# Attention of a three-part kernel regrouped by pairs of heads, with one vector operation for copy and column maximum and other engine orders

## The chip, the cores and the metric

The program runs on one core of a Trainium2 chip. The metric is device time in microseconds (us) of one execution, everything included, from the first instruction to the end of the last store. Smaller is better.

## The reference

Three stages follow one another. B = 8 batches, H = 8 heads, S = 512 tokens, 32 state rows, D = 64, all in float32.

```python
# 1. attention between tokens x (B,H,S,D) and state (B,H,32,D), both ways
scores = scale * x @ state^T ; a = softmax over the 32 states ; xread = a @ state
scores2 = scale * state @ x^T ; a2 = softmax over the 512 tokens ; sread = a2 @ x
rows = concat([xread, sread]) laid out as (4352, 512)
# 2. mixture of experts, the best expert per row (8 experts, 512 -> 1024 -> 512)
logits = normalised(rows) @ normalised(emb)^T / tau
out[r] = gate[r] * (relu(rows[r] @ w1[e]) @ w2[e])
# 3. dense MLP 512 -> 2048 -> 512
h = x @ w_in ; g = h * clip(h + 3, 0, 6) / 6 ; out = g @ w_out
```

## The kernel before

**Attention.** The work of the first stage is cut into 16 groups: batch `b` and quad `q` (four of the eight heads), group number g = 2b + q. Four heads have 4 x 32 = 128 state rows, so a group fills 128 partitions. The four heads stand in two chunks of two heads, 128 rows of `xT` each; the transposed state `stT` is block diagonal with 128 columns per chunk, and the two chunks are added up in PSUM bank 0 (`scores`, L513). The second product there (L519) makes the scores' share in the router logits. The state for the reads (`bd`) is block diagonal over four heads: 256 columns, 4 columns of ones for the softmax sums, 32 for the logits, 292 together.

**Order on each engine** is written by hand, one queue per engine, with semaphores between them; the loop runs over batches and holds two groups.

- TensorE: `scores` of the next group, `turn_weights` of this group (eight transposes, column weights L527 into bank 3, row weights L533 into bank 2), `turn_scores` of the next (L541), then `reads` of this group: row reads (L550, four products of 292 columns) and column reads (L554, four of 256 columns, added up in bank 3).
- ScalarE: `softmax_inputs` copies the scores from PSUM (L813), `turned_weights` copies both turned weights (L818, L820), `exponentials` (L827, L830), `squares` of the finished rows (L838, four with an accumulator read each).
- VectorE: `shifts` (copy of the logit share L1018, column maximum L1020 from the copied scores, its scaling L1022, row maximum L1025, subtraction L1027), `rows_out` (L1035 to L1042), `state_rows` (sum of logit shares L1053 or L1055 and L1058, L1061, L1063, and the four scalings L1068 of 32 x 64 that bring the state reads out of the diagonal blocks of bank 3).
- SyncE (`group`, `store`): loads of a group's scores and values, then the stores of the group two back. A load waits until the buffer of the group two back is free.
- GpSimd: loads 512 KB of expert weights per chunk and splits it into two parts (L438 and L397); `load_early` takes one chunk per group, 16 in all for the first two experts. It loads 13 during attention, the rest behind it.

**Between the stages** the rows' logits give a routing table (L1105 to L1174), and TensorE counts and sorts with small matmuls (L602, L606, L610, L618). Then GpSimd gathers 41 tiles of 128 rows by expert (L451); the first two go straight to `xs`, the others by way of `x_slots`. It then writes the sorted list (L457) and splits the weights of the later experts when the weights before them are done with (`split_set`).

**The experts** run 41 tiles: `turn_x` (L634), `first_products` (L646, 24 matmuls), `turn_hidden` (L670), `second_products` (L677, 24 matmuls). The dense MLP follows (L760, L774).

Of the kernel before, what the change touches and what calls it, by code (L numbers as in the profile page):

```python
# [31 lines left out]
ALU = mybir.AluOpType  # L32
# [16 lines left out]
QO = QC + HQ  # L49
QW = QO + HQ * E  # L50
# [6 lines left out]
BOTH = 12  # L57
SETS = E + HALF
SCALE = 1.0 / float(np.sqrt(D))
WORK = 10146  # L60
LAST = SLOT_TILES - 1
# [8 lines left out]
def program(nc, xT_in, x_in, st_in, stT_in, embT_in, tau_in, w1_in, w2_in, win_in, wout_in, out):  # L70
# [5 lines left out]
    with ExitStack() as ctx:  # L76
# [50 lines left out]
        stT = [a(2, P) for _ in range(2)]  # L127
# [9 lines left out]
        rmax, rsum, rrec = a(TPB * HQ), a(TPB, HQ), a(TPB, HQ)  # L137
        lgq, lgs = a(TPB * HQ, E), a(TPB, E)
        cmx, cmax, csum, csg, crec = a(2), a(2), a(2), a(2), a(2)
        sr = [a(D) for _ in range(2)]  # L140
# [34 lines left out]
        token_p = sb("token_p", [P, 1])  # L175
        emb_bd = sb("emb_bd", [P, KD, HQ * E])
# [29 lines left out]

        def f32(ap):
            return ap.bitcast(F32)
# [21 lines left out]
        col_top = sem("col_top")  # L230
# [60 lines left out]
        def _(sp):  # L291
# [3 lines left out]
            def store(b, q):  # L295

                g = 2 * b + q
                sp.wait_ge(xq_copied, g + 1)
                sp.dma_start(x_rows_b[b][:, :, q * QC:(q + 1) * QC] if isinstance(b, int) else
                             x_rows_b[bass.ds(b, 1), :, :, q * QC:(q + 1) * QC].rearrange("a p t c -> (a p) t c"),  # L300
                             xq[q]).then_inc(x_stored[q], 16)
                sp.wait_ge(sr_copied, 4 * (g + 1))
                dst = s_rows_b[b] if isinstance(b, int) else s_rows_b[bass.ds(b, 1)].rearrange("a h s d -> (a h) s d")
                sp.dma_start(dst[q * HQ:(q + 1) * HQ], sr[q]).then_inc(x_stored[q], 16)

            def group(b, q, earlier):
                g = 2 * b + q

                wait_count(sp, pe_se, g - 1)
                src = xT_in[bass.ds(b, 1), 2 * q:2 * q + 2].rearrange("a k p s -> (a p) k s")  # L310
                sp.dma_start(xT[q], src).then_inc(a_loaded[q], 16)
                sp.dma_start(stT[q], stT_in[bass.ds(b, 1), q:q + 1].rearrange("a c p k s -> (a c p) k s"))\
                  .then_inc(a_loaded[q], 16)
                wait_count(sp, pe_sr, g - 1)
                sp.dma_start(xtok[q], x_in_b[bass.ds(b, 1), :, :, q * QC:(q + 1) * QC].rearrange("a p t c -> (a p) t c"))\
                  .then_inc(b_loaded[q], 16)
                sp.dma_start(bd[q][:, 0:QO], st_in[bass.ds(b, 1), q:q + 1].rearrange("a c p n -> (a c p) n"))\
                  .then_inc(b_loaded[q], 16)
                if earlier:
                    store(b - 1, q)  # L320

            for q in range(2):
                group(0, q, False)
            with sp.Fori(1, B) as b:
                for q in range(2):
                    group(b, q, True)


            for q in range(2):
                sp.wait_ge(x_stored[q], 2 * 16 * (B - 1))  # L330
            sp.wait_ge(w_ready, BOTH)
# [3 lines left out]
            for q in range(2):  # L335

                sp.wait_ge(sr_copied, 4 * (2 * B - 1 + q))
                for h in range(HQ):
                    c0 = q * QC + h * D
                    sp.dma_start(r_x[last:P, 1, c0:c0 + D], sr[q][h * NS:(h + 1) * NS, :]).then_inc(st_last, 16)  # L340
                store(B - 1, q)
# [12 lines left out]
        def _(pool):  # L354
# [64 lines left out]
            def early_buffer(n):  # L419
                return n % 2 if n < BOTH else 0  # L420

            def load_early(n):
                pool.wait_ge(pe_xr, min(n + 1, 2 * B))
                earlier = [k for k in range(n) if early_buffer(k) == early_buffer(n)]
                if earlier:
                    pool.wait_ge(w_ready, earlier[-1] + 1)
                load_raw(pool, n // CHUNKS, n % CHUNKS, raw_ring[early_buffer(n)], raw_early[early_buffer(n)])

            load_early(0)
            for n in range(2 * CHUNKS):  # L430
                if n < BOTH:
                    load_early(n + 1)
                slot, c = n // CHUNKS, n % CHUNKS
                whole = raw_ring[early_buffer(n)]
                uses = len([k for k in range(n + 1) if early_buffer(k) == early_buffer(n)])
                pool.wait_ge(raw_early[early_buffer(n)], 16 * uses)
                at = slot * WSLOT + c * RAW + (W1H if c < KD else W2H - KD * RAW)
                pool.tensor_copy(W[:, at:at + RAW], whole).then_inc(hi_made, 1)  # L438
                pool.wait_ge(hi_made, n + 1)
                lo_part(slot, c, whole)  # L440
                if BOTH <= n < 2 * CHUNKS - 1:
                    load_early(n + 1)

            pool.wait_ge(tokens_listed, 1)
            for q in range(2):
                pool.wait_ge(x_stored[q], 2 * 16 * B)
            for j in range(SLOT_TILES):
                first = 0 if j % 4 >= 2 else 1
                if j // 4 > first:
                    pool.wait_ge(slots_stored[j % 4], 16 * (j // 4 - first))  # L450
                pool.indirect_dma_start(xs[j] if j < 2 else gat[j % 4], None, x_rows,  # L451
                                        bass.IndirectOffsetOnAxis(ap=slot_token[:, j:j + 1], axis=0))\
                    .then_inc(xs_first[j] if j < 2 else gathered[j % 4], 16)

# [51 lines left out]
        def _(pe):  # L506

            def scores(b, q):
# [3 lines left out]
                for p in range(2):  # L512
                    mm = pe.matmul(PS[:, 0, :], stT[q][:, p], xT[q][:, p], start=(p == 0), stop=(p == 1))  # L513
# [4 lines left out]
                for p in range(2):  # L518
                    mm = pe.matmul(PS[:, 1, 0:HQ * E], stT[q][:, p], emb_bd[:, 2 * q + p], start=(p == 0), stop=(p == 1))  # L519
                mm.then_inc(pe_se, 1)  # L520

            def turn_weights(b, q):
                g = 2 * b + q
                pe.wait_ge(col_exp, g + 1)
                wait_count(pe, sr_copied, 4 * g)
                for t in range(TPB):
                    mm = pe.transpose(PS[:, 3, t * P:(t + 1) * P], col_e[:, t * P:(t + 1) * P], ident[:])  # L527
                mm.then_inc(pe_e2t, 1)
                pe.wait_ge(row_exp, g + 1)
                wait_count(pe, e1t_copied, g)  # L530
# [3 lines left out]
                mm.then_inc(pe_e1t, 1)  # L534

# [8 lines left out]
            def reads(b, q):  # L544
# [4 lines left out]
                for t in range(TPB):  # L549
                    mm = pe.matmul(PS[:, 4 + t, 0:QW], row_aT[:, t * P:(t + 1) * P], bd[q], start=True, stop=True)  # L550
                mm.then_inc(pe_xr, 1)
                pe.wait_ge(e2t_copied, g + 1)
                for t in range(TPB):
                    mm = pe.matmul(PS[:, 3, 0:QC], col_eT[:, t * P:(t + 1) * P], xtok[q][:, t],  # L554
                                   start=(t == 0), stop=(t == TPB - 1))
# [8 lines left out]
            mm.then_inc(emb_norms, 1)  # L564
            scores(0, 0)
            turn_scores(0, 0)
            scores(0, 1)
            turn_weights(0, 0)
            turn_scores(0, 1)
            reads(0, 0)  # L570
            with pe.Fori(1, B) as b:
                scores(b, 0)
                turn_weights(b - 1, 1)
                turn_scores(b, 0)
                reads(b - 1, 1)
                scores(b, 1)
                turn_weights(b, 0)
                turn_scores(b, 1)
                reads(b, 0)
            turn_weights(B - 1, 1)  # L580
# [113 lines left out]

            pe.wait_ge(tables_made, 2)
# [106 lines left out]
        def _(act):  # L802
# [5 lines left out]
            def softmax_inputs(b, q):  # L808
                g = 2 * b + q
                act.wait_ge(pe_st, g + 1)  # L810
                wait_count(act, col_max, g)
                wait_count(act, col_exp, g)
                act.activation(st_sb, PS[:, 0, :], ACT.Copy).then_inc(st_copied, 1)  # L813

            def turned_weights(b, q):
                g = 2 * b + q
                act.wait_ge(pe_e2t, g + 1)
                act.activation(col_eT, PS[:, 3, :], ACT.Copy).then_inc(e2t_copied, 1)  # L818
                act.wait_ge(pe_e1t, g + 1)
                act.activation(row_aT, PS[:, 2, :], ACT.Copy).then_inc(e1t_copied, 1)  # L820

            def exponentials(b, q):
# [6 lines left out]
                act.wait_ge(row_shifted, g + 1)  # L829
                act.activation(row_e, row_e, ACT.Exp, scale=SCALE).then_inc(row_exp, 1)  # L830

            def squares(b, q):
                g = 2 * b + q
                act.wait_ge(xq_copied, g + 1)
                for t in range(TPB):
# [4 lines left out]

            softmax_inputs(0, 0)
            exponentials(0, 0)
            softmax_inputs(0, 1)
            turned_weights(0, 0)
            exponentials(0, 1)
            squares(0, 0)
            with act.Fori(1, B) as b:
                softmax_inputs(b, 0)
                turned_weights(b - 1, 1)
                exponentials(b, 0)  # L850
# [464 lines left out]
```

## Time and profile before

| | |
|---|---|
| Median of 3 runs | 1459.33 us (1457.16 to 1460.54) |
| Profiled execution, time | 1456.15 us |
| Profiled execution, span | 1454.4 us |
| TensorE busy | 1371.9 us, 94% |
| VectorE, ScalarE, GpSimd busy | 39%, 22%, 29% |
| Attention: first row reads (g = 0) to last (g = 15) | 15.86 to 153.22 us |
| First product of the experts | 193.52 us |

The span is what the profiler sees, first to last instruction. TensorE's weight loads (PEld) are listed apart from its matmuls (PE). A float32 product shows as two matmul records and two weight loads, so four products of 292 columns are "x8". A matmul record's end is modelled and reaches past the start of the next one, so lengths of TensorE's work are taken from one start to the next start.

### The profile page before, as it was taken

The page shows a single profiled execution, that of the slowest core. Times are in us where ns is not written, and L with a number is a line of the kernel's source. Part 1 is how long each engine was busy: PE and PEld are TensorE (multiplying, and loading weights), DVE is VectorE, ACT ScalarE, POOL GpSimd, SP SyncE. Part 2 cuts the span into 40 slices and gives each one's busy share as a digit, 9 for nine tenths or more (in the row PEclk, how much of TensorE's full clock was granted, in tenths as well). Part 3 has the DMA queues.
Part 4 walks back from the last instruction along what each step waited for, and adds up shares of the span by engine and source line. Part 5 has one row for each costly group of instructions (what it writes and reads, how often), then busy time and mean ns, then how long its engine had stood idle before and what let it go on. Part 6 is the DMA issues. An engine that isn't in the chain of part 4 may idle for free. (4 is left out here: it accounts for less than half of the span.)

```text
span 1454.4 us, 19882 instructions
## 1 busy us (share of the span) xinstructions
PE 1371.9 (94%) x6421; PEld 1120.4 (77%) x6422; DVE 571.0 (39%) x1005; ACT 313.3 (22%) x643; POOL 422.1 (29%) x348
## 2 busy tenths in 40 slices
PE   7888479999999999997999999999999999999996
PEld 5566358888888888885888878888788887888886
DVE  6777522222222222225444444344444444443443
ACT  4555312222222222223111111111111111111111
POOL 2445244653488351767202020020200202001010
PEclk9999779999999999998999999999999999999999
DMA  6778278822355332534101010010100101001000
GB/s 217 251 259 256 88 212 284 249 46 101 102 175 184 111 114 87 178 130 140 29 0 59 1 58 0 0 58 0 58 0 0 58 0 58 0 2 42 1 29 15
DMA packets 71964, 132.67 MB, mean 91 GB/s; under 512 B 10528, under 2 KB 31072, under 8 KB 71936
## 3 DMA queue, kind: packets, MB, share of 16 engines
q1 hardware_dynamic: 48208, 74.25, 15.3%
q0 software_dynamic: 12208, 37.08, 8.3%
q10 hardware_dynamic: 11520, 20.98, 4.7%
q8 instruction: 17, 0.28, 0.1%
q14 instruction: 11, 0.09, 0.0%
HBM read 93.36 MB, written 38.85 MB: 91 GB/s over the span
## 5 line engine op out<-in xcount | busy, mean ns | idle before, releaser
L774 PE MATMUL PS<-weights,operands 128*128 128x512 f32 x1632 | 397.0, 392 | 2.8 <-DVE operands L1226 2.8
L760 PE MATMUL PS<-operands,weights 128*128 128x512 f32 (+1 forms) x1728 | 395.5, 379 | 0.0
L760 PEld LDWEIGHTS PS<-operands,weights 128*128 128x128 f32 x1728 | 315.2, 189 | 61.5
L774 PEld LDWEIGHTS PS<-weights,operands 128*128 128x128 f32 x1632 | 303.6, 188 | 68.3 <-DVE operands L1226 3.6
L478 POOL DMA_INDIRECT out<-work,sorted_words x34 | 33.4, 983 | 678.1 <-ACT work L967 670.4
L961 ACT ACTIVATE operands<-work 128x512 fp32r<-128x512 f32 (+1 forms) x144 | 87.7, 609 | 635.4 <-DVE work L1220 635.4
L646 PE MATMUL PS<-weights,operands 128*128 x888 | 216.1, 400 | 3.3 <-DVE operands L1180 3.3
L1218 DVE TENSOR_SCALAR work<-PS 128x512 f32<-128x512 f32 (+1 forms) x144 | 95.3, 662 | 314.2 <-PE PS L760 314.2
L677 PE MATMUL PS<-weights,operands 128*128 x888 | 212.1, 395 | 0.9 <-DVE operands L1191 0.9
L646 PEld LDWEIGHTS PS<-weights,operands 128*128 128x128 f32 x888 | 166.8, 191 | 38.3 <-issue 3.9
L677 PEld LDWEIGHTS PS<-weights,operands 128*128 128x128 f32 x888 | 164.0, 188 | 34.4 <-issue 1.2
L1226 DVE TENSOR_TENSOR operands<-work,operands 128x512 fp32r<-128x512 f32 (+1 forms) x144 | 97.0, 674 | 103.8 <-ACT operands L961 103.8
L397 POOL TENSOR_TENSOR weights<-raw_weights,weights 128x1024 fp32r<-128x1024 f32 x48 | 114.1, 2376 | 3.9
L1180 DVE TENSOR_TENSOR operands<-PS,operands 128x512 fp32r<-128x512 f32 x41 | 28.4, 692 | 219.2 <-ACT operands L902 219.2
L1220 DVE SCALAR_TENSOR_TENSOR work<-work,PS 128x512 f32<-128x512 f32 (+1 forms) x144 | 94.8, 658 | 4.9
L896 ACT ACTIVATE work<-PS 128x512 f32<-128x512 f32 x82 | 44.6, 598 | 186.0 <-PE PS L646 186.0
L909 ACT ACTIVATE operands<-PS 128x512 fp32r<-128x512 f32 x82 | 44.7, 597 | 180.3 <-PE PS L670 174.0
L1186 DVE COPY work<-PS 128x512 f32<-128x512 f32 x41 | 28.3, 691 | 134.2 <-PE PS L677 133.6
L404 POOL CAST weights<-raw_weights 128x1024 fp32r<-128x1024 f32 x32 | 34.2, 1070 | 149.7 <-POOLq L411 119.0
L397 POOL TENSOR_TENSOR weights<-work,weights 128x1024 fp32r<-128x1024 f32 x32 | 64.2, 2008 | 2.6
L1191 DVE TENSOR_TENSOR operands<-PS,operands 128x512 fp32r<-128x512 f32 x82 | 52.9, 686 | 17.1 <-ACT operands L909 17.1
L451 POOL DMA_INDIRECT work<-x_rows,slot_token x41 | 39.1, 954 | 70.0 <-DMA x_slots<-work 43.4
(160 smaller groups left out, 892.2 us busy)
## 6 DMA issues: line engine op xcount, KB each, us to landing
raw_weights<-in_w SPq DMA_DIRECT2D x24, 512.0 KB, 3.4
work<-in_w SPq DMA_DIRECT2D x24, 512.0 KB, 3.4
y_slots<-work ACTq DMA_DIRECT2D x41, 256.0 KB, 2.2
x_slots<-work SPq DMA_DIRECT2D x39, 256.0 KB, 4.0
work<-x_slots ACTq DMA_DIRECT2D x39, 256.0 KB, 2.8
work<-in_xT SPq DMA_DIRECT2D x16, 512.0 KB, 4.1
work<-in_x SPq DMA_DIRECT2D x16, 512.0 KB, 4.8
raw_weights<-in_w POOLq DMA_DIRECT2D x16, 512.0 KB, 3.8
```

The costliest lines, as they stand in the source:

```text
L397: pool.tensor_tensor(W[:, at + lo:at + lo + RAW], whole, f32(W[:, at + hi:at + hi + RAW]), ALU.subtract).then_inc(w_ready, 1)
L646: return pe.matmul(PS[:, 1 + n, :], x[:, k], W[:, bass.ds(off + (w + k * FE + n * 512), 512)], start=(k == 0 and x is xTh and w == W1H), s ...
L677: return pe.matmul(PS[:, 5, :], h[:, k], W[:, bass.ds(off + (w + k * DM), 512)], start=(k == 0 and h is hTh and w == W2H), stop=(k == KE - ...
L760: mm = pe.matmul(PS[:, up_bank(s, f), 0:n], W[:, c0:c0 + P], y[k][:, 0:n], start=(k == 0 and y is yTh and w == W1H), stop=(k == KD - 1 and ...
L774: mm = pe.matmul(PS[:, 4 + t, :], g[f % 2][:, t * P:(t + 1) * P], W[:, c0:c0 + DM], start=(f == 0 and g is gh and w == W2H), stop=(f == 15 ...
L896: act.activation(hid[:, n * 512:(n + 1) * 512], PS[:, 1 + n, :], ACT.Relu).then_inc(relu_done, 1)
L909: act.activation(ops[:, 1024 + n * 512:1536 + n * 512], PS[:, 3 + n, :], ACT.Copy)\
L961: act.activation(gh[f % 2][:, 0:n], hact[f % 2][:, 0:n], ACT.Copy).then_inc(gh_made, 1)
L1191: dve.tensor_tensor(ops[:, 2048 + n * 512:2560 + n * 512], PS[:, 3 + n, :], f32(ops[:, 1024 + n * 512:1536 + n * 512]), ALU.subtract)\
L1218: dve.tensor_scalar(clip[f % 2][:, 0:n], h, 3.0, 0.0, ALU.add, ALU.max).then_inc(clip_done, 1)
L1220: dve.scalar_tensor_tensor(out=hact[f % 2][:, 0:n], in0=clip[f % 2][:, 0:n], scalar=6.0, in1=h, op0=ALU.min, op1=ALU.mult).then_inc(act_do ...
L1226: dve.tensor_tensor(gl[f % 2][:, 0:n], hact[f % 2][:, 0:n], f32(gh[f % 2][:, 0:n]), ALU.subtract)\
```

## The change

- A product works on a pair of heads. The two chunks of `scores` write 64 columns of the array each, to partitions 0 to 63 and 64 to 127, and are no longer added. Row reads take 64 rows and 146 columns (`QW` = 128 + 2 + 16) per pair, into different banks; column reads write 64 partitions and 128 columns per pair. State tables in memory have half the bytes.
- `tensor_tensor_reduce` on VectorE reads the scores from PSUM, writes `st_sb` and the column maximum. ScalarE's copy L813 and the reduction L1020 go.
- The state reads now stand in one block, so one scaling of 128 x 128 takes the place of the four L1068. The big product of `rows_out` (L1039) is two.
- The turned weights share bank 2: row weights are turned first, column weights only behind the row reads.
- Other orders on ScalarE, VectorE and SyncE. Loads are issued one group further ahead. The state is stored with four transfers.
- GpSimd takes 8 weight chunks during attention, one in two groups. The other 8 are split between the gathers of the rows, six gathers ahead.
- 18, 8 and 16 matmuls (bfloat16, 256 columns) whose result nobody reads stand in front of the first expert products (`spare`).

```diff
 scores(b, q):
-    mm = pe.matmul(PS[:, 0, :], stT[q][:, p], xT[q][:, p], start=(p == 0), stop=(p == 1))
+    mm = pe.matmul(PS[two_heads(p), 0, :], stT[q][:, p], xT[q][:, p], start=True, stop=True)
...
+def turn_row_weights(b, q):            # waits row_exp(g), e2t_copied(g-1); 4 transposes to bank 2
+def turn_col_weights(b, q):
+    g = 2 * b + q
+    pe.wait_ge(col_exp, g + 1)
+    pe.wait_ge(e1t_copied, g + 1)
+    for t in range(TPB):
+        mm = pe.transpose(PS[:, 2, t * P:(t + 1) * P], col_e[:, t * P:(t + 1) * P], ident[:])
+    mm.then_inc(pe_e2t, 1)
...
 row_reads:
-    mm = pe.matmul(PS[:, 4 + t, 0:QW], row_aT[:, t * P:(t + 1) * P], bd[q], start=True, stop=True)
+    for p in range(2):
+        mm = pe.matmul(xr[:, p, t, 0:QW], row_aT[two_heads(p), t * P:(t + 1) * P], bd[q][two_heads(p), :],
+                       start=True, stop=True)
 col_reads:
+    wait_count(pe, sr_copied, g)
-    mm = pe.matmul(PS[:, 3, 0:QC], col_eT[:, t * P:(t + 1) * P], xtok[q][:, t],
+    mm = pe.matmul(PS[two_heads(p), 3, 0:PAIR], col_eT[:, t * P + p * D:t * P + (p + 1) * D],
+                   xtok[q][:, t, heads], start=(t == 0), stop=(t == TPB - 1), skip_group_check=True)
...
+def reads(b, q):                       # TensorE
+    row_reads(b, q)
+    turn_col_weights(b, q)
+    col_reads(b, q)
+def group(b, q, next_b):               # TensorE
+    scores(next_b, 1 - q)
+    turn_row_weights(b, q)
+    turn_scores(next_b, 1 - q)
+    reads(b, q)
...
+spare(18)
 pe.wait_ge(tables_made, 2)
 turn_x(0, 0)
+spare(8)
 first_products(0)
 turn_x(1, 1)
 turn_hidden(0)
+spare(16)
 first_products(1)
...
+def group(b, q, next_b, squared):      # ScalarE
+    copy_row_weights(b, q)
+    col_exponentials(next_b, 1 - q)    # waits col_max(next) and, as before, pe_e2t of the group before it
+    squares(squared, 1 - q, (0, 1))
+    copy_col_weights(b, q)
+    squares(squared, 1 - q, (2,))
+    row_exponentials(next_b, 1 - q)
+    squares(squared, 1 - q, (3,))
...
+dve.tensor_tensor_reduce(out=st_sb, in0=PS[:, 0, :], in1=one[:].to_broadcast((P, S)), scale=1.0,
+                         scalar=-3e38, op0=ALU.mult, op1=ALU.max, accum_out=cmx[:, q:q + 1])
-    for h in range(HQ):
-        dve.tensor_scalar(sr[q][pr, :], PS[pr, 3, h * D:(h + 1) * D], crec[pr, q:q + 1], None, ALU.mult)
+    dve.tensor_scalar(sr[q], PS[:, 3, 0:PAIR], crec[:, q:q + 1], None, ALU.mult)
...
+def group(b, q, earlier, read):        # VectorE
+    col_shifts(b, q)
+    state_rows(earlier, q)
+    row_shifts(b, q)
+    rows_out(read, 1 - q)
...
+ahead = 6                              # GpSimd, behind attention
+for j in range(ahead): gather_x(j)
+for n in range(2): load_early(CHUNKS + n)
+for n in range(CHUNKS):
+    gather_x(ahead + n)
+    split_early(CHUNKS + n)
+    ...load_early(CHUNKS + n + 2)
```

## Rows read from the trace of the kernel before

**Rows 1.** The page: the span.
```profile
span 1454.4 us, 19882 instructions
```

**Rows 2.** Stretches: length, busy time per engine (instructions), TensorE clock, DMA share, GB/s.
```profile
16.00:153.00 137.00, 114.42 (x528) 82.50 (x528) 99.82 (x244) 74.39 (x209) 58.60 (x45) 0.99 0.77 247
```

**Rows 3.** Timeline of TensorE, row reads of g = 0, 8, 9, 10, 14, 15.
```profile
15.86 2.21 PE L550 MATMUL PS<-work 128*128 128x292 f32 x8 [0.39 <-ACT work L820]
...
91.36 2.21 PE L550 MATMUL PS<-work 128*128 128x292 f32 x8 [0.35 <-issue]
99.72 2.21 PE L550 MATMUL PS<-work 128*128 128x292 f32 x8 [0.37 <-issue]
109.79 2.21 PE L550 MATMUL PS<-work 128*128 128x292 f32 x8 [0.35 <-issue]
...
144.94 2.21 PE L550 MATMUL PS<-work 128*128 128x292 f32 x8 [0.35 <-issue]
153.22 2.21 PE L550 MATMUL PS<-work 128*128 128x292 f32 x8 [0.78 <-issue]
```

**Rows 4.** Timeline 85.6 to 97 us, all engines.
```profile
85.52 2.35 POOL L397 TENSOR_TENSOR weights<-raw_weights,weights 128x1024 fp32r<-128x1024 f32 x1
85.87 2.04 DVE L1058 TENSOR_TENSOR logits<-logits,work 128x32 f32 x1 [0.15 <-DVE work L1055]
...
87.29 0.42 ACT L838 ACTIVATE sq_scratch<-work 128x256 bf16<-128x256 f32 x1
...
87.71 0.58 ACT L813 ACTIVATE work<-PS 128x512 f32<-128x512 f32 x1
...
89.48 0.66 PE L527 MATMUL PS<-ident,work 128*128 128x128 f32 x4 [1.47 <-DVE work L1068]
...
89.68 0.69 DVE L1020 TENSOR_REDUCE work<-work 128x1 f32<-128x512 f32 x1
...
91.15 0.72 ACT L827 ACTIVATE work<-work 128x512 f32<-128x512 f32 x1
...
93.40 1.89 PE L554 MATMUL PS<-work 128*128 128x256 f32 x8
...
95.13 1.88 PE L513 MATMUL PS<-work 128*128 128x512 f32 x4
...
96.85 0.53 PE L519 MATMUL PS<-emb_bd,work 128*128 128x32 f32 x4
```

**Rows 5.** Timeline, weight loads of transposes at 90 us; small matmuls of the routing stage.
```profile
89.87 0.47 PEld L533 LDWEIGHTS PS<-ident,work 128*128 128x128 f32 x4
90.31 0.47 PEld L541 LDWEIGHTS PS<-ident,work 128*128 128x128 f32 x4
...
172.24 0.10 PEld L610 LDWEIGHTS PS<-counts_mask,work 16*128 16x128 bf16 x1 [0.45 <-issue]
...
184.67 1.16 PEld L618 LDWEIGHTS PS<-work 128*128 128x128 bf16 x17 [1.18 <-DVE work L1151]
```

**Rows 6.** Stretches of 2 us, columns as in Rows 2.
```profile
52.00:54.00 2.00, 2.00 (x9) 1.64 (x8) 0.58 (x2) 1.74 (x4) 0.00 (x0) 0.50 0.61 177
...
158.00:160.00 2.00, 0.00 (x0) 0.00 (x0) 1.66 (x8) 1.94 (x9) 0.00 (x0) 1.00 0.50 188
160.00:162.00 2.00, 1.41 (x8) 1.41 (x8) 0.00 (x0) 1.97 (x4) 1.84 (x2) 0.70 0.04 8
```

**Rows 7.** Timeline of TensorE: turn of tile 0; first products of tiles 0, 1, 5.
```profile
190.49 1.09 PE L634 MATMUL PS<-ident,work 128*128 128x128 f32 x4 [4.47 <-DMA work<-x_rows,slot_token]
...
193.52 7.98 PE L646 MATMUL PS<-weights,operands 128*128 x24 [1.94 <-DVE operands L1180]
...
204.65 7.31 PE L646 MATMUL PS<-weights,operands 128*128 x24 [1.31 <-DVE operands L1180]
...
255.36 5.74 PE L646 MATMUL PS<-weights,operands 128*128 x24
```

**Rows 8.** Timeline of GpSimd: its first weight split behind gathers and list.
```profile
347.40 1.03 POOL L404 CAST weights<-raw_weights 128x1024 fp32r<-128x1024 f32 x1 [23.16 <-POOLq L411]
```

More of the change, by code:

```diff
@@ L48 @@
 QC = HQ * D
-QO = QC + HQ
-QW = QO + HQ * E
+PAIR = 2 * D
+QO = PAIR + 2
+QW = QO + 2 * E
 HALF = FM // FE
@@ L126, in program @@
         xT = [a(2, S) for _ in range(2)]
-        stT = [a(2, P) for _ in range(2)]
+        stT = [a(2, PAIR // 2) for _ in range(2)]
         xtok = [a(TPB, QC) for _ in range(2)]
@@ L136, in program @@
         xq = [a(TPB, QC) for _ in range(2)]
-        rmax, rsum, rrec = a(TPB * HQ), a(TPB, HQ), a(TPB, HQ)
-        lgq, lgs = a(TPB * HQ, E), a(TPB, E)
+        rmax, rsum, rrec = a(TPB * HQ), a(2 * TPB, 2), a(2 * TPB, 2)
+        lgq, lgs = a(2, 2 * TPB, E), a(TPB, E)
         cmx, cmax, csum, csg, crec = a(2), a(2), a(2), a(2), a(2)
-        sr = [a(D) for _ in range(2)]
+        sr = [a(PAIR) for _ in range(2)]
         early = xq[1].rearrange("p t c -> p (t c)")
@@ L175, in program @@
         token_p = sb("token_p", [P, 1])
+        one = sb("one", [P, 1])
         emb_bd = sb("emb_bd", [P, KD, HQ * E])
@@ L306, in group @@
[L306 to L331, printed above, removed]
+            def load_scores(b, q, ahead=0):
+                wait_count(sp, pe_se, 2 * b + (2 * ahead + q - 1))
+                src = xT_in[ahead:][bass.ds(b, 1), 2 * q:2 * q + 2].rearrange("a k p s -> (a p) k s")
+                sp.dma_start(xT[q], src).then_inc(a_loaded[q], 16)
+                sp.dma_start(stT[q], stT_in[ahead:][bass.ds(b, 1), q:q + 1].rearrange("a c p k s -> (a c p) k s"))\
+                  .then_inc(a_loaded[q], 16)
@@ new lines, in store_state, with step @@
+            def store_state(b, q, ahead=0):
+                sp.wait_ge(sr_copied, 2 * b + (2 * ahead + q + 1))
+                for h in range(HQ):
+                    sp.dma_start(s_rows_b[ahead:][bass.ds(b, 1), q * HQ + h].rearrange("a s d -> (a s) d"), state_read(q, h))\
+                      .then_inc(x_stored[q], 16)
+            load_scores(0, 0)
+            load_values(0, 0)
+            load_scores(0, 1)
+            load_values(0, 1)
+            load_scores(1, 0)
+            def step(b, ahead):
+                load_scores(b, 1, ahead + 1)
+                if ahead:
+                    store_state(b, 1, ahead - 1)
+                load_values(b, 0, ahead + 1)
+                store_x(b, 0, ahead)
+                load_scores(b, 0, ahead + 2)
+                store_state(b, 0, ahead)
+                load_values(b, 1, ahead + 1)
+                store_x(b, 1, ahead)
@@ new lines, in _ @@
+            step(0, 0)
+            with sp.Fori(0, B - 3) as b:
+                step(b, 1)
+            load_scores(B - 1, 1)
+            store_state(B - 3, 1)
+            load_values(B - 1, 0)
+            store_x(B - 2, 0)
+            store_state(B - 2, 0)
+            load_values(B - 1, 1)
+            store_x(B - 2, 1)
+            store_state(B - 2, 1)
+            store_x(B - 1, 0)
+            sp.wait_ge(x_stored[0], STORES * (B - 1) + 16)
+            sp.wait_ge(x_stored[1], STORES * (B - 1))
@@ L417, in split_set, with split_early, gather_x @@
                 split_part(n_set, slot, range(KD, CHUNKS))
-            def early_buffer(n):
-                return n % 2 if n < BOTH else 0
             def load_early(n):
[L423 to L427, printed above, removed]
+                load_raw(pool, n // CHUNKS, n % CHUNKS, raw_ring[n % 2], raw_early[n % 2])
+            def split_early(n):
+                slot, c = n // CHUNKS, n % CHUNKS
+                pool.wait_ge(raw_early[n % 2], 16 * (n // 2 + 1))
+                at = slot * WSLOT + c * RAW + (W1H if c < KD else W2H - KD * RAW)
+                pool.tensor_copy(W[:, at:at + RAW], raw_ring[n % 2]).then_inc(hi_made, 1)
+                pool.wait_ge(hi_made, n + 1)
+                lo_part(slot, c, raw_ring[n % 2])
             load_early(0)
-            for n in range(2 * CHUNKS):
-                if n < BOTH:
+            for n in range(CHUNKS):
+                if n + 1 < CHUNKS:
+                    pool.wait_ge(pe_xr, 2 * n + 1)
+                    wait_count(pool, w_ready, n)
                     load_early(n + 1)
[L433 to L442, printed above, removed]
+                split_early(n)
             pool.wait_ge(tokens_listed, 1)
             for q in range(2):
-                pool.wait_ge(x_stored[q], 2 * 16 * B)
-            for j in range(SLOT_TILES):
+                pool.wait_ge(x_stored[q], STORES * B)
+            def gather_x(j):
                 first = 0 if j % 4 >= 2 else 1
@@ L453, in _ @@
                     .then_inc(xs_first[j] if j < 2 else gathered[j % 4], 16)
+            ahead = 6
+            for j in range(ahead):
+                gather_x(j)
+            for n in range(2):
+                load_early(CHUNKS + n)
+            for n in range(CHUNKS):
+                gather_x(ahead + n)
+                split_early(CHUNKS + n)
+                if n + 2 < CHUNKS:
+                    pool.wait_ge(w_ready, CHUNKS + n + 1)
+                    load_early(CHUNKS + n + 2)
+            for j in range(ahead + CHUNKS, SLOT_TILES):
+                gather_x(j)
             pool.wait_ge(tokens_sorted, 1)
@@ L518, in scores @@
                 for p in range(2):
-                    mm = pe.matmul(PS[:, 1, 0:HQ * E], stT[q][:, p], emb_bd[:, 2 * q + p], start=(p == 0), stop=(p == 1))
+                    mm = pe.matmul(PS[two_heads(p), 1, 0:2 * E], stT[q][:, p], emb_bd[:, 2 * q + p, p * 2 * E:(p + 1) * 2 * E],
+                                   start=True, stop=True)
                 mm.then_inc(pe_se, 1)
-            def turn_weights(b, q):
+            def turn_row_weights(b, q):
                 g = 2 * b + q
[L524 to L528, printed above, removed]
                 pe.wait_ge(row_exp, g + 1)
-                wait_count(pe, e1t_copied, g)
+                wait_count(pe, e2t_copied, g)
                 rows = row_e.rearrange("p (t h) s -> p t (h s)", t=TPB)
@@ L542, in turn_scores, with row_reads @@
                 mm.then_inc(pe_sn, 1)
-            def reads(b, q):
+            def row_reads(b, q):
                 g = 2 * b + q
@@ L564, in _ @@
             mm.then_inc(emb_norms, 1)
+            def reads(b, q):
[7 more added lines that the diff above has]
+                reads(b, q)
             scores(0, 0)
             turn_scores(0, 0)
[L567 to L570, printed above, removed]
+            group(0, 0, 0)
             with pe.Fori(1, B) as b:
[L572 to L580, printed above, removed]
+                group(b - 1, 1, b)
+                group(b, 0, b)
+            turn_row_weights(B - 1, 1)
             reads(B - 1, 1)
@@ L693, in second_products, with spare @@
                             unused().then_inc(tiles_done, 1)
+            def spare(count):
+                for _ in range(count):
+                    pe.matmul(PS[:, 7, 0:256], ones_bf[:], counts_mask[:, 0].rearrange("p t e -> p (t e)")[:, 0:256],
+                              start=True, stop=True)
+            spare(18)
             pe.wait_ge(tables_made, 2)
             turn_x(0, 0)
+            spare(8)
             first_products(0)
@@ L828, in exponentials, with row_exponentials, squares @@
                                accum_out=csum[:, q:q + 1]).then_inc(col_exp, 1)
-                act.wait_ge(row_shifted, g + 1)
+            def row_exponentials(b, q):
+                act.wait_ge(row_shifted, 2 * b + q + 1)
                 act.activation(row_e, row_e, ACT.Exp, scale=SCALE).then_inc(row_exp, 1)
-            def squares(b, q):
+            def squares(b, q, tiles):
                 g = 2 * b + q
                 act.wait_ge(xq_copied, g + 1)
-                for t in range(TPB):
+                for t in tiles:
                     n = 4 * b + t
@@ L839, in squares @@
                                    accum_out=sumsq[:, bass.ds(n, 1), q]).then_inc(sq_done, 1)
[L841 to L846, printed above, removed]
[L847 to L857 removed]
+            def group(b, q, next_b, squared):
+                copy_row_weights(b, q)
+                col_exponentials(next_b, 1 - q)
+                if squared is not None:
+                    squares(squared, 1 - q, (0, 1))
+                copy_col_weights(b, q)
+                if squared is not None:
+                    squares(squared, 1 - q, (2,))
+                row_exponentials(next_b, 1 - q)
+                if squared is not None:
+                    squares(squared, 1 - q, (3,))
+            col_exponentials(0, 0)
+            row_exponentials(0, 0)
+            group(0, 0, 0, None)
+            with act.Fori(1, B) as b:
+                group(b - 1, 1, b, b - 1)
+                group(b, 0, b, b - 1)
+            copy_row_weights(B - 1, 1)
+            squares(B - 1, 0, (0, 1))
+            copy_col_weights(B - 1, 1)
+            squares(B - 1, 0, (2, 3))
+            squares(B - 1, 1, range(TPB))
             def state_tile(t):
```

138 lines of the change are left out of this document (75 added, 63 removed).

## The prediction

> **What bounds the kernel now.** I read the span first [rows 1], then stretches, the timeline of TensorE, and the timelines of the others at one group. From 193.5 us on come the experts' and the MLP's products, which the diff leaves alone. So the change can act in two places: attention, and the first expert tiles.
>
> In attention no engine is full: over 137 us TensorE is busy 114.4, VectorE 99.8, ScalarE 74.4, the DMA engines 0.77 [rows 2]. The distance between row reads is the time of a group, and it has two values: 8.36 us (91.36 to 99.72) and 10.07 us (99.72 to 109.79) [rows 3]. Over 14 groups it is (144.94 - 15.86) / 14 = 9.22 us, the last is 8.28. The long groups hold L1058, a sum of 32 columns that takes 2.04 us because it ends only with GpSimd's L397, begun at 85.52 for 2.35 us; the turn L527 then stands 1.47 us for VectorE [rows 4]. The short groups are nearly TensorE's own work: column reads 1.73 us (93.40 to 95.13), scores 1.72 (95.13 to 96.85), then L519 and transposes at 0.44 us for four [rows 4, 5].
>
> **What the change removes.** ScalarE's copy (0.58 us), L1020 (0.69) and three of four scalings go, and VectorE's stall on L397 becomes rare, since GpSimd splits a chunk in every second group only. The DMA work falls by about a sixth: half of a 512 KB chunk and half of the 258 KB of state tables, 385 KB, out of 2.3 MB a group. All this takes VectorE and DMA off the path. The saving is capped by what then ends last.
>
> **What ends last then.** Column weights are turned behind the row reads. ScalarE's exponential of the next column weights must wait for that turn (one buffer), and ScalarE's queue holds this exponential and two squares ahead of the copy of the turned column weights. TensorE's column reads wait for the copy, and behind them in its queue stand the next scores. So the work is one ring, TensorE to ScalarE to TensorE to VectorE to TensorE. From one row reads to the next, in us:
>
> 1. Row reads, 16 records of 146 columns with 128 stationary columns. L550 needs 2.04 (91.36 to 93.40) for the same columns [rows 3, 4]. The two pairs use disjoint halves of the array and different banks. If they run side by side, half remains and one record more, 1.1. A full weight load paces at 0.11 (four from 89.87 to 90.31 [rows 5]), 16 of them 1.76. I take 1.76 between 1.1 and 2.04.
> 2. Turn of the column weights until ScalarE starts: 0.66 as L527 [rows 4] and a hand-over: 0.70.
> 3. Exponential about 0.75 to the next start (0.72 busy, an accumulator read behind it), one square 0.65, the last 0.42 (87.29 to 87.71), copy 0.60 [rows 4]: 2.42. Hand-over 0.1.
> 4. Column reads: 1.73 without overlap; side by side 0.91; matmuls have been issued with their loads at 1.16 / 17 = 0.07 [rows 5], 16 of them 1.1. I take 1.1.
> 5. Scores: four records of 0.43. Side by side three remain, 1.28, else 1.72. The logit share and its end 0.5 to 0.62. I take 1.78, at most 2.34.
> 6. VectorE: logit copy 0.22, the new operation. The trace has no such operation; a reduction over the same 512 columns takes 0.69 [rows 4], and it also writes them. I take 0.69, up to 0.9 if reading out the maximum costs extra. With hand-over: 1.01.
> 7. Turn of the scores 0.43.
> 8. Change of the shape of the array. The one load with another number of rows than the matmul ahead started only after 0.45 idle [rows 5], though loads of one shape run ahead. I take 0.2 for each of the two changes in the open (into and out of the row reads), 0.4; between 0 and 0.9. The Trainium skill, page "TensorEngine Tiling (Array Packing)", section "Key Properties", says the same, that a change of the tiling mode drains TensorE. By that rule the drain comes at each switch, which speaks against this change; by rows alone the sum holds it already.
>
> Sum: 1.76 + 0.70 + 2.42 + 0.10 + 1.10 + 1.78 + 1.01 + 0.43 + 0.40 = 9.70 us, against 9.22. The gap that the new order opens (terms 2 and 3, some 3 us without a product) eats what the pairs save. Over 14 groups: +6.7 us. The last ring has no scores: about 7.9 against 8.28, -0.4. VectorE does not bound it: its own work there, 99.8 us over 15 groups, becomes about 5.7 us a group. Transfers have more than a group of lead, and SyncE's three additional stores a group are issue time beside the ring.
>
> **The clock.** In attention it fell to half once, about 52 us, after VectorE's stall [rows 6]; it also fell after the idle 158 to 160. The new gap of term 3 recurs in every group and is as long as the latter with four transposes in it, so I expect more falls. One fall and return cost 7.31 - 5.74 = 1.57 us in expert tile 1 [rows 7]. I take 4 further falls with 1.3 in the open, +5, between 0 and 14 (+22).
>
> **First expert tiles.** Tiles 0 and 1 ran at the low clock for part: 7.98 and 7.31 against 5.74 us, together 3.8 [rows 7]. The `spare` matmuls are put where TensorE waits for the gather and for the splits; 18 at the low clock are 18 x 0.213 = 3.8 us, in a wait of 4.47 [rows 7]. The 16 at the end can overshoot by 0.3. I take -3.5; between -3.8 and +2 (if the clock does not rise).
>
> **GpSimd's moved splits.** Eight times about 3.4 = 27 us move behind attention, in gaps of the gathers. The cover is the 23.16 us that GpSimd stands idle before its next split [rows 8], plus those gaps; the second expert's weights are due only when the first expert's tiles end, about 347 us. I take 0; uncovered it would be at most 27 - 23 = 4 us.
>
> **Sum:** 6.7 - 0.4 + 5 - 3.5 = +7.8 on the profiled execution of 1456.15 us (span 1454.4 and 1.75 around it). The median of the runs is 3.2 higher. Forecast: 1459.3 + 7.8 = 1467 us.
>
> **Rivals.**
>
> *The pairs overlap fully and the clock holds (faster).* The place is TensorE: terms 1, 4 and 5 become 1.1, 0.91 and 1.68, the changes of shape 0.2 in all, so 8.55 us a group: -9.4 over 14, -0.9 in the last, -3.5 at the experts, +2 for falls: 1447.5 us. For it speak the weight loads that run beside matmuls all through the trace; against it, that no row shows two products at a time. It decides from 9.3 us a group downwards. The Trainium skill, "TensorE: Matmul & The Clock Gate", section "Part 3: Packing small matmuls — row/col tiling", says that matmuls on distinct row or column groups run at the same time, starting some 4 ns apart. By that rule this case is what to expect of the three terms, if it holds for float32 and small loads; it says nothing against terms 2 and 3.
>
> *The pairs do not overlap (the change doesn't do what it says).* Terms 1, 4 and 5 are 2.04, 1.73 and 2.34: 11.17 us a group, +27.3 over 14, -3.5, and +8 for falls: about 1491 us. For it: a half-wide product costs a record's whole time wherever one row of this trace shows it. Against it: disjoint halves.
>
> *The clock stays low for much of attention.* TensorE's 6 us of work in the ring double: +3 us or more a group, 1510 us. Against it: the scores and column reads give a dense stretch in each group.
>
> **How the numbers follow.** Forecast 0.40, full overlap 0.27, no overlap 0.28, low clock 0.05. The forecast's own range is 1459 to 1475. The range is 1447 to 1491: it reaches to both rivals, about 0.1 stays out at each end. A measurement here can tell 0.2%, 2.9 us. Faster: the 0.27 and 0.03 of the forecast; same: 0.12 of the forecast; slower: the rest, 0.58.
>
> **What would show it.** The distance between row reads (9.7; 8.5 or 11.2 for the rivals); ScalarE's copy of the column weights about 2.4 us behind the end of their turn, with TensorE idle there; the distance from column reads to scores (1.1 or 1.7); the granted clock in attention; 5.7 us for the first product of tile 0. The prediction is wrong if the ring's place is taken by another wait, such as a load that lands late, or if the exponential finds its turn already done.

## The result

| | before | after |
|---|---|---|
| Median | 1458.24 us (4 runs) | 1445.74 us (1444.81 to 1446.12, 4 runs) |
| Ratio after / before | | 0.9911, 95% interval 0.9894 to 0.9928 |
| Span of the profiled execution | 1454.4 us | 1443.1 us |

The change made the kernel 12.5 us faster. The forecast was 7.8 us slower, and the time lies 1.3 us below the range. The ring that the prediction described (TensorE to ScalarE to TensorE to VectorE to TensorE) is there; it turns faster than it was reckoned.

The page of after, the lines that answer to [rows 1] and to the table of engines:

```profile
span 1443.1 us, 20558 instructions
## 1 busy us (share of the span) xinstructions
PE 1346.1 (93%) x6719; PEld 1099.0 (76%) x6720; DVE 544.8 (38%) x990; ACT 299.9 (21%) x627; POOL 422.8 (29%) x348
```

The stretch of [rows 2] in after (length, busy time of PE, PEld, DVE, ACT, POOL, clock, DMA share, GB/s). TensorE has 23 us less work in it, VectorE 22 us less, the transfers are lighter, and the clock's mean fell from 0.99 to 0.90 (the last row reads now start at 143.00, so the stretch holds 10 us of the next stage):

```profile
16.00:153.00 137.00, 91.14 (x820) 64.43 (x818) 77.99 (x239) 67.60 (x210) 31.88 (x23) 0.90 0.68 212
```

One group at the high clock, from the row reads at 84.75 to the next at 92.76, timeline of TensorE (start, us, what, idle before and its releaser). It answers to [rows 4]; L600 are row reads, L582 the turn of the column weights, L611 column reads, L558 and L564 scores, L574 and L590 the other turns:

```profile
84.75 1.26 PE L600 MATMUL PS<-work 64*128 64x146 f32 x16
85.94 0.66 PE L582 MATMUL PS<-ident,work 128*128 128x128 f32 x4
89.08 1.09 PE L611 MATMUL PS<-work 128*64 128x128 f32 x16 [2.47 <-ACT work L885]
90.00 1.03 PE L558 MATMUL PS<-work 128*64 128x512 f32 x4
90.86 0.24 PE L564 MATMUL PS<-emb_bd,work 128*64 128x16 f32 x4
91.03 0.66 PE L574 MATMUL PS<-ident,work 128*128 128x128 f32 x4
92.17 0.66 PE L590 MATMUL PS<-ident,work 128*128 128x128 f32 x4 [0.48 <-DVE work L1100]
92.76 1.26 PE L600 MATMUL PS<-work 64*128 64x146 f32 x16
```

The same stretch on ScalarE: after the turn, the exponential L892, two squares L905, and only then the copy L885 that the column reads wait for:

```profile
86.69 0.72 ACT L892 ACTIVATE work<-work 128x512 f32<-128x512 f32 x1 [2.38 <-PE PS L582]
...
87.41 0.40 ACT L905 ACTIVATE sq_scratch<-work 128x256 bf16<-128x256 f32 x1
...
88.03 0.42 ACT L905 ACTIVATE sq_scratch<-work 128x256 bf16<-128x256 f32 x1
...
88.45 0.58 ACT L885 ACTIVATE work<-PS 128x512 f32<-128x512 f32 x1
```

Against that, the eight column-read products of half width take 0.92 us from start to start (89.08 to 90.00) and the scores 0.86. The new VectorE operation costs 0.68 and an accumulator read of 0.08:

```profile
91.43 0.68 DVE L1100 CUSTOM_DVE_ANT_0 work<-PS,one 128x512 f32<-128x512 f32 x1
...
92.03 0.08 DVE L1100 DVE_READ_ACCUMULATOR2_ANT work<- 128x1 f32 x1
```

The row reads of after that answer to [rows 3], g = 0, 8, 9, 10, 14, 15. From 84.75 on, groups alternate between 8.01 us (84.75 to 92.76) and 9.16 us (92.76 to 101.92):

```profile
16.66 1.26 PE L600 MATMUL PS<-work 64*128 64x146 f32 x16
...
84.75 1.26 PE L600 MATMUL PS<-work 64*128 64x146 f32 x16
...
92.76 1.26 PE L600 MATMUL PS<-work 64*128 64x146 f32 x16
...
101.92 1.26 PE L600 MATMUL PS<-work 64*128 64x146 f32 x16
...
136.26 1.26 PE L600 MATMUL PS<-work 64*128 64x146 f32 x16
...
143.00 1.26 PE L600 MATMUL PS<-work 64*128 64x146 f32 x16 [0.73 <-issue]
```

The long groups hold a fall of the clock from its high level (1.00) to the low one (0.50). It comes behind the gap of 2.57 us at 94.6 to 97.2 and lasts through scores and turns (columns as in [rows 6]):

```profile
96.00:98.00 2.00, 0.83 (x16) 0.83 (x18) 0.65 (x2) 1.87 (x7) 0.00 (x0) 1.00 0.71 244
98.00:100.00 2.00, 2.00 (x15) 0.91 (x12) 0.00 (x0) 0.43 (x3) 0.00 (x0) 0.59 0.17 36
100.00:102.00 2.00, 1.98 (x10) 1.34 (x10) 1.73 (x9) 0.60 (x1) 0.00 (x0) 0.56 1.04 347
```

And the first expert products, which answer to [rows 7], tiles 0, 1 and 2:

```profile
183.49 5.71 PE L706 MATMUL PS<-weights,operands 128*128 x24 [1.06 <-DVE operands L1271]
...
193.34 5.73 PE L706 MATMUL PS<-weights,operands 128*128 x24
...
205.62 5.74 PE L706 MATMUL PS<-weights,operands 128*128 x24
```

**Where the time came from**, profile against profile: until the first row reads +0.8 us (16.66 for 15.86); 14 groups 119.60 for 129.08, -9.5; the last one 6.74 for 8.28, -1.5; from there to the first product of tile 0 40.49 for 40.30, +0.2; tiles 0 and 1, from there to the first product of tile 2, 22.13 for 25.00, -2.9. That is -12.9 us. Later the passage from the experts to the MLP gives back 1.7 us, for there the clock stood lower in this execution (second product at 637.62 to the first L843 at 671.62, 34.0 us; before 32.3). The whole is -11.3; the medians differ by 12.5.

### The profile page after: what moved, and what is told of

Read it like the earlier page. It is cut to its first block and busy times, and to the rows that moved or that the text cites. A ratio compares the mean times of both kernels' runs of the same rounds, so it can differ in the third digit from the quotient of the medians.

```text
span 1443.1 us, 20558 instructions
## 1 busy us (share of the span) xinstructions
PE 1346.1 (93%) x6719; PEld 1099.0 (76%) x6720; DVE 544.8 (38%) x990; ACT 299.9 (21%) x627; POOL 422.8 (29%) x348
## 5 line engine op out<-in xcount | busy, mean ns | idle before, releaser
L843 PE MATMUL PS<-weights,operands 128*128 128x512 f32 x1632 | 397.0, 391 | 3.0 <-DVE operands L1317 3.0
L843 PEld LDWEIGHTS PS<-weights,operands 128*128 128x128 f32 x1632 | 303.5, 188 | 68.7 <-DVE operands L1317 3.6
```

Of the source, the lines that this page charges most:

```text
L843: mm = pe.matmul(PS[:, 4 + t, :], g[f % 2][:, t * P:(t + 1) * P], W[:, c0:c0 + DM], start=(f == 0 and g is gh and w == W2H), stop=(f == 15 ...
```

## The experiments

All are compared with the kernel before, run beside them on the same chip (1457.6 to 1458.3 us); "the changed kernel" is the 1445.74 us of the result.

**1. ScalarE's order.**

```diff
 copy_row_weights(b, q)
+squares(squared, 1 - q, (0, 1, 2))
 col_exponentials(next_b, 1 - q)
-squares(squared, 1 - q, (0, 1))
 copy_col_weights(b, q)
-squares(squared, 1 - q, (2,))
 row_exponentials(next_b, 1 - q)
 squares(squared, 1 - q, (3,))
```

> The changed kernel with one order changed on ScalarE: three of the four squares stand ahead of the column exponential (where ScalarE waits some 2.4 us for the turn), the fourth behind the row exponential; the copy of the turned column weights comes directly behind the column exponential. Theory (the ring through ScalarE sets the group): the gap of TensorE before the column reads goes from 2.47 us to about 1.4, a group at the high clock from 8.01 us to 6.97, and with shorter gaps the clock falls less often; 15 groups give -15 us for the order and up to -8 for the clock: 1423 to 1431 us. Rival (VectorE, the transfers or a load that lands late end last, and the gap is only slack): the same as the changed kernel, 1446 us, with the wait moved to another place.

Measured: 1422.04 us, ratio 0.9748 (0.9731 to 0.9764), 23.7 us under the changed kernel and 1 us below the expected range. The gap before the column reads is 1.44 to 1.52 us, two groups take 14.03 us (79.98 to 94.01), and the clock is 1.00 in attention:

```profile
79.98 1.26 PE L600 MATMUL PS<-work 64*128 64x146 f32 x16
81.18 0.66 PE L582 MATMUL PS<-ident,work 128*128 128x128 f32 x4
83.35 1.09 PE L611 MATMUL PS<-work 128*64 128x128 f32 x16 [1.52 <-ACT work L885]
...
94.01 1.26 PE L600 MATMUL PS<-work 64*128 64x146 f32 x16
```

So the ring through ScalarE's queue set the time of a group, as the prediction's section on what ends last had it.

**2. Do the pairs run side by side?** The same records in another order, so that neighbours in TensorE's queue use the same half:

```diff
 row_reads, col_reads:
-for t in range(TPB):
-    for p in range(2):
+for p in range(2):
+    for t in range(TPB):
```

> The changed kernel with the loops over the pair and over the token block exchanged in the row and column reads: the same 16 + 16 records with the same columns, but neighbours in the queue use the same half of the array. Scores are left alone. Theory (the pairs gain because neighbours on different halves run side by side): row reads 1.19 -> 2.0 us, column reads 0.92 -> 1.7, a group +1.6 us, some +22 us over the changed kernel less what the clock gives back, 1460 to 1470 us, slower than before. Rival (a half product is cheap by itself, whatever its neighbour): 1446 us, row and column reads unchanged.

Measured: 1475.31 us, ratio 1.0108 (1.0085 to 1.0130), 29.6 us over the changed kernel, 5 us above the expected range and slower than before. The row reads take 1.80 us at the high clock (39.80 to 41.60) instead of 1.19, and their 16 weight loads 1.65 instead of 1.05; a group is 10.8 us on average ((168.09 - 16.62) / 14) instead of 8.54:

```profile
39.80 1.65 PEld L600 LDWEIGHTS PS<-work 64*128 64x128 f32 x16 [0.17 <-issue]
39.80 1.86 PE L600 MATMUL PS<-work 64*128 64x146 f32 x16
41.60 0.66 PE L582 MATMUL PS<-ident,work 128*128 128x128 f32 x4
44.72 2.24 PE L611 MATMUL PS<-work 128*64 128x128 f32 x13 [2.47 <-ACT work L885]
46.54 1.11 PE L558 MATMUL PS<-work 128*64 128x512 f32 x1
46.75 0.85 PE L611 MATMUL PS<-work 128*64 128x128 f32 x3
```

The work is the same and only its order differs, so running the halves of the reads side by side is worth these 29.6 us, the extra time at the low clock included (0.84 from 16 to 153 us against 0.90; the column reads shown ran partly at it). A half product is not cheap by itself: that rival expected no change. The Trainium skill, "TensorE: Matmul & The Clock Gate", section "Part 3: Packing small matmuls — row/col tiling", says that matmuls on distinct row or column groups run concurrently. By that rule the trace agrees, for float32: the row reads of 146 columns take 1.19 us for 1.80. The scores of 512 columns, whose order no run changed, take 0.86 (90.00 to 90.86) for 1.72 at full width [rows 4].

**3. The clock.**

```diff
 row_reads(b, q)
 turn_col_weights(b, q)
+for _ in range(8):
+    pe.matmul(PS[:, 0, 0:P], ident[:], ident[:], start=True, stop=True)
 col_reads(b, q)
```

> The changed kernel with 8 float32 products of ident with ident (128 columns, to bank 0, result unused) behind the turn of the column weights, in TensorE's gap. They take about 1.7 of the 2.47 us. Theory (the clock falls because of this gap, in every second group, at 1.15 us each): the granted clock in attention is 1.00, every group takes 8.0 us, 14 groups save 7.5 us: 1438 us. Rival (the falls come from the other light stretch or from low activity overall): falls stay, and at the low clock the filling is 3.4 us and longer than the gap, so 1450 us or more.

Measured: 1434.70 us, ratio 0.9838 (0.9822 to 0.9855), 11.0 us under the changed kernel. The granted clock is 1.00 and the 14 groups take 112.06 us (16.62 to 128.68), 7.5 less; 0.9 more came by the first expert product, the rest, some 2 us, up to and at the passage to the MLP. Work that nobody reads, put in TensorE's gap, makes the kernel faster:

```profile
16.00:140.00 124.00, 105.85 (x1064) 85.77 (x1061) 77.54 (x237) 63.98 (x201) 31.89 (x23) 1.00 0.73 230
```

**4. VectorE's stall in the kernel before.**

```diff
 state_rows, kernel before, odd groups:
-    dve.tensor_reduce(lgs, shares, ...) ; dve.tensor_tensor(lg, lg, lgs, ALU.add)   # ahead of
     for h in range(HQ): dve.tensor_scalar(sr[q][pr, :], ...)
+    dve.tensor_reduce(lgs, shares, ...) ; dve.tensor_tensor(lg, lg, lgs, ALU.add)   # behind
```

> The kernel before with one order changed on VectorE: in odd groups the reduction and the sum of the logit shares (L1055, L1058) stand behind the four scalings of the state reads instead of ahead of them. Theory (VectorE's stall on GpSimd's L397 is on the path of the long groups, 10.07 us): the scalings come 1.8 us earlier, the sum waits little or where nothing waits for it, long groups become 8.4 to 8.8 us, -9 to -11 us: 1447 to 1450 us. Rival (the load of the next scores ends last in the long groups anyway): its wait grows by what the stall loses, 1455 to 1458 us.

Measured: 1451.12 us, ratio 0.9945 (0.9928 to 0.9962), 7.2 us under the kernel before, where the first theory gave 9 to 11. The rival has the rest. Up to g = 14 the turn L527 stood 7.5 us in all for VectorE's scalings in the profile of before, and here it doesn't wait for them at all; the waits for the load of the next scores grew from 7.1 to 10.2 us in all. One of them:

```profile
93.60 1.98 PE L513 MATMUL PS<-work 128*128 128x512 f32 x4 [1.60 <-DMA work<-in_stateT]
```

So both the stall and the late loads stood in the old kernel's way, and the change removed both: over groups 1 to 14 of after no wait of TensorE for a load shows. Which of its parts removed the late loads (lighter tables, earlier issue, fewer weight chunks) no run tells.

**5. and 6. The turn ahead of the row reads, then both orders.**

```diff
 reads(b, q):
-    row_reads(b, q)
     turn_col_weights(b, q)
+    row_reads(b, q)
     col_reads(b, q)
```

> The changed kernel with one order changed on TensorE: the column weights are turned ahead of the row reads, not behind them. ScalarE's order (exponential, two squares, copy) stays. Theory (the ring turn, exponential, squares, copy, column reads sets the group, 8.01 us at the high clock): the row reads, 1.19 us, now run inside the gap, so a group takes about 6.8 us, and the gap left without products is 1.3 us, so the clock stays up; 14 groups save 14 x (8.54 - 6.85) = 24 us: about 1422 us. Rival (the state of the clock follows the low mean load of TensorE, not the one gap): the falls stay and give back 7 us: 1430 us.

Measured: 1417.84 us, ratio 0.9730 (0.9713 to 0.9747), 27.9 us under the changed kernel and 4 us below the expected 1422. A pair of groups takes 13.45 us (76.68 to 90.13), the clock is 1.00.

> Both orders: column weights turned ahead of the row reads, and on ScalarE one square ahead of the column exponential, the copy directly behind it, three squares behind the row exponential. The ring alone would take about 5.8 us a group. Theory: another resource ends last before that; the transfers of a group (2.0 MB) take 6.2 us at the 323 GB/s that the kernel before moved per full share, VectorE's work is 5.1 to 5.5 us. So 6.2 to 6.4 us a group, with waits of TensorE or VectorE for loads, 9 to 12 us under the squares order alone (1422): 1410 to 1413 us. Rival (the ring goes on deciding): 5.8 us, 1405 us. Rival (the ScalarE queue ends last, 5.1 us and waits): no gain over 1422.

Measured: 1407.86 us, ratio 0.9663 (0.9646 to 0.9681), 3.4% under the kernel before: the fastest that computes everything, 2 us below the expected range. Most groups take 5.7 us, so the ring goes on deciding in them, but single ones took 7.8 and 7.1 us, 6.0 on average. Over 30 us the DMA share is 1.00:

```profile
60.00:90.00 30.00, 25.32 (x274) 18.85 (x272) 26.19 (x80) 22.58 (x68) 8.29 (x7) 1.00 1.00 331
```

The expected 6.2 us from transfers was too much: at 331 GB/s 2.0 MB take 6.0, an estimate that happens to be the average. Experiment 7 tests it.

**7. What ends last in that kernel.**

```diff
 load_early(n), 2 <= n < CHUNKS:
-    load_raw(...)                                      # 512 KB
+    pool.dma_start(raw_ring[n % 2][:, 0:P], src[:, 0:P]).then_inc(raw_early[n % 2], 16)   # 64 KB
```

> The kernel with both orders (1407.9 us), and six of the eight weight chunks that are loaded during attention bring 64 KB instead of 512 KB; the rest of those weights is left out of the computation, the splits run on what lies in the buffer. Theory (the transfers end last in a few groups, those of 7.8 and 7.1 us, where the DMA share is 1.0): 2.7 MB less is 8 us of transfers, the long groups become 5.7 us, 3 to 5 us in all: 1403 to 1405 us. Rival (the long groups come from the order of SyncE's queue, a store ahead of a load): they stay, 1408 us.

The run leaves most of six weight chunks out, so its output is not the reference's. Measured: 1406.11 us, ratio 0.9646 (0.9633 to 0.9659); the interval overlaps that of 6, and the expected 1403 to 1405 was not reached. The DMA share from 60 to 90 us fell from 1.00 to 0.89. The groups up to g = 7 are all 5.6 to 5.7 us, but later ones take 6.0 to 6.9, and the 14 groups together 84.4 us (17.35 to 101.78) against 84.0 (17.34 to 101.36). So the theory failed: fewer bytes move the long groups and do not shorten attention. In the later groups TensorE waits for VectorE, and VectorE, at its first work on the row reads, for the store of the rows two groups back, which frees the buffer:

```profile
72.25 0.17 DVE L1126 TENSOR_SCALAR work<-PS 128x16 f32<-128x16 f32 x1 [1.42 <-DMA x_rows<-work]
```

There are eight such waits, 6.9 us in all (in 6 five, 2.6 us, and two of 2.50 and 1.81 us, in the two long groups, that show ScalarE's squares as releaser). That the stores and SyncE's queue of issues, which was not changed, hold these groups is read from the waits; no run tests it.

**8. and 9. The unread products ahead of the experts**, taken out of the changed kernel and out of the kernel of experiment 6:

```diff
-spare(18)
-spare(8)
-spare(16)
```

> The changed kernel without the 18, 8 and 16 unread products ahead of the first expert tiles. Theory (they bring the clock up ahead of the products): tile 0's first product takes 7.5 to 8 us again and tile 1's up to 7.3, so +2.9 us over the changed kernel, 1448.5 us. Rival (the clock would have come up by itself as TensorE gets there in another phase, or the products wait for the gathers): 1446 us.

Measured: 1445.62 us, ratio 0.9920 (0.9905 to 0.9936), the same as with them; the expected 2.9 us did not come. In its profile tile 0's first product takes 8.00 us again, but tile 1's stays at 5.71 without the 16 products ahead of it. The first product of tile 2 comes 2.3 us later, of which 0.9 had gathered by the last row reads and only 1.1 lie between the first products of tiles 0 and 2 (23.22 us for 22.13):

```profile
184.66 8.00 PE L706 MATMUL PS<-weights,operands 128*128 x24 [1.93 <-DVE operands L1268]
...
195.62 5.71 PE L706 MATMUL PS<-weights,operands 128*128 x24 [1.13 <-DVE operands L1268]
```

> The kernel with both orders (1407.9 us) without the 42 unread products ahead of the first expert tiles. Theory (they bring the clock up): tile 0's first product takes 8 us in place of 5.7, +2.3 us at least: 1410 to 1411 us. Rival (the change of 2 us is given back later, as the equal times of the changed kernel with and without them would say): 1407.9 us.

Measured: 1410.32 us, ratio 0.9675 (0.9662 to 0.9689), 2.5 us over the kernel with them, though the two intervals overlap. Here the same distance is 23.35 us for 21.33. The profiles thus show a local gain both times, 1.1 and 2.0 us; that the total moves by it is not shown.

No run takes the new VectorE operation or GpSimd's moved chunks out by themselves, so what each is worth in attention is not shown.

## Why the prediction was wrong

The mechanism was read rightly: VectorE and the loads left the path, and the ring of turn, exponential, two squares, copy, column reads took their place. The gap of TensorE was given as some 3 us and is 2.47, the copy ends 2.4 us behind the turn, as forecast. What failed is the sum of the ring, 9.70 us for 8.01, and there the choices between the bounds. Every row of the table erred to the slow side:

| step | forecast us | measured us |
|---|---|---|
| 1 row reads | 1.76 | 1.19 |
| 2, 3 turn, exponential, squares, copy | 3.22 | 3.14 |
| 4 column reads | 1.10 | 0.92 |
| 5 scores, logit share | 1.78 | 1.34 |
| 6 VectorE, new operation | 1.01 | 0.83 |
| 7, 8 turn of scores, change of shape | 0.83 | 0.59 |
| sum | 9.70 | 8.01 |

**Step 1** is the largest miss, 0.57 us a group. The pace of a weight load of 128 rows and 128 columns, 0.11 us, was taken for loads of 64 rows. The trace of after has 16 of those in 1.05 us, 0.066 each:

```profile
84.75 1.05 PEld L600 LDWEIGHTS PS<-work 64*128 64x128 f32 x16 [0.33 <-issue]
```

The loads overlap like the products: with the halves in turn (experiment 2) the same 16 take 1.65 us, and the row reads 1.80. So the 1.76 that was taken is the price without overlap. The row of the nearest shape was not a bound here, since it showed loads that use the whole array. Both halves together need 1.19 us, 0.1 more than the lower bound.

**Step 5** had the lower bound itself wrong. Side by side, it counted three record times of 0.43 us for the four records of the scores, 1.28; they took 0.86, two record times, so two records ran at a time throughout. The logit share and its end took 0.48, as was taken.

**Step 8** stands near its size. Row reads are 16 loads of 0.066 and 0.14 more, and the turn of the scores takes 0.59 instead of 0.44: together some 0.3 us for two changes of shape, where 0.4 was taken. The table has one of them in step 1. The Trainium skill, "TensorEngine Tiling (Array Packing)", section "Key Properties", has a change of mode drain TensorE; by that rule the trace agrees, at some 0.15 us each.

**The last group** took 6.74 us against 7.9, by the same terms. Over the 14 groups the ring at the high clock alone would give 14 x (8.01 - 9.22) = -16.9 us, where +6.7 stood.

**The clock** went the way that was forecast and further: a fall in seven of the 14 groups, some 1.2 us each. Over the 14 groups that is 7.5 us more than 14 x 8.01 (a short first group of 7.00 us is in it), against 5. Experiment 3 shows that the clock stays up when the gap is filled; in experiments 1 and 5 a gap of 1.3 to 1.5 us, with nothing filled in, kept it at 1.00 too. All three also have TensorE busy for more of the time, so the gap itself and the lower load are not told apart. Two errors of opposite sign met by luck: the faster rival's 8.55 us a group and 1447.5 us look exact against 8.54 and 1445.7, but it had the clock hold and the ring at 8.55. The low-clock rival (1510 us) did not come: the mean was 0.90.

**The first expert tiles** gave 2.9 us in the profile against 3.5. The two first products gained 3.9 us; a longer wait for ScalarE ahead of the turn of tile 0's hidden rows (1.06 us for 0.25) took 0.8 of it and the 16 last unread products 0.2. By experiment 8 only some 1.1 us of the 2.9 come from the unread products, for tile 1's first product takes 5.71 us without them too. **GpSimd's moved splits** cost nothing, as forecast: from tile 2's first product to the last run of 24 second products it is 432.0 us (205.62 to 637.62), before 432.1 (218.52 to 650.61).

**The rival without overlap** (1491 us) comes nearest to experiment 2: without overlap in the reads, its scores still overlapping, that kernel is at 1475.3 and slower than before. So overlap decided the sign. The prediction gave overlap a chance of 0.67 in all, but its forecast used only half of what it gives.

## What to carry to other kernels

When two half-width products touch disjoint halves of the array, put them next to each other in the queue: the order alone was worth 2%. When a gap opens on TensorE, look at what stands in the other engine's queue between its releaser and the copy that it waits for; moving the squares out of there was worth 24 us, the clock's share included. A gap that comes back in every iteration can have a second price, the clock, and it can be measured by filling it.

## What the runs showed of the hardware

- Products on different halves overlap in float32, and so do their weight loads: 16 loads of 64 x 128 take 1.05 us when neighbours in the queue use different halves and 1.65 when they use the same one.
- A following product of the free half can start early. In experiment 2 a score product starts at 46.54, before the last three column-read records, which stand ahead of it in the queue, at 46.75.
- Unread products in a gap of 2.5 us brought the clock from 0.90 to 1.00 and the kernel 11 us.
- A sum of 32 columns on VectorE took 2.04 us beside GpSimd's L397 [rows 4] and 0.19 us in after, with GpSimd idle:

```profile
84.16 0.19 DVE L1147 TENSOR_TENSOR logits<-logits,work 128x32 f32 x1
```
